# One outer loop around both expert loops of TensorE, 0/1 products in line between them

### What is the reference?

```python
for e in range(E):                      # first layer, x is (3072, 384)
    mask = expert_idx == e
    h = np.maximum(x[mask] @ w1[e], 0.0)
    out[mask] = gate_w[mask, None] * (h @ w2[e])
...
do_compute = x @ w_skip > 0             # second layer, on the output of the first
e_idx = np.argmax(xc @ w_gate, axis=1)  # xc = x[do_compute]
...
out[do_compute] = xc + y                # y: the same expert computation, scaled by the gate
```

### What was edited?

TensorE's two loops over experts stand in one outer loop of two passes. In its first pass each inner loop makes one empty pass, and then the work before the first layer is done; in the second pass both layers run, with the end of the first layer and the 0/1 products in line between the two inner loops. Twelve products of zeros are added ahead of the 0/1 products. VectorE writes the 0/1 matrices before it computes the gates. SyncE pads the second expert's area early, and loads the residual's rows straight into their own tile; VectorE, not ScalarE, waits for them. The bodies of the units are only moved.

```diff
-        def over_experts(engine, m, unit, before_units=None):
+        def over_experts(engine, m, unit, real=None):
 
 
             small_size, large_size = SIZES[m]
-            if before_units is None:
+            if real is None:
                 engine.wait_ge(plan_ready[m], 1)
-            with engine.Fori(0, E if before_units is None else E + 1) as e:
-                entry = e + 1 if before_units is None else e
+            with engine.Fori(0, E if real is None else in_range(real * (E - 1) + 1, 1, E)) as e_loop:
+                entry = e_loop + 1 if real is None else in_range(e_loop + real, 0, E)
+                e = e_loop if real is None else entry
 ...
-                        settle(engine)
-                if before_units is not None:
-                    settle(engine)
-                    with engine.If(e < 1):
-                        before_units()
                         settle(engine)
                 settle(engine)
 ...
                 pad(0)
+                if m == 1:
+                    pad(1)
 ...
                 sp.sem_inc(f["residual"], 1)
-                sp.wait_ge(f["xt"], KD)
-                sp.wait_ge(pads_in[1], 16)
+                sp.wait_ge(pads_in[1], 32)
+                sp.wait_ge(f["residual"], 2)
                 for k in range(MIXED_SLOTS):
                     sp.wait_ge(row_sent[k], rows_there)
                 settle(sp)
-                sp.dma_start(xs[:], rows_at(0, 3)).then_inc(rows_again, 16)
+                sp.dma_start(resid[:], rows_at(0, 3)).then_inc(rows_again, 16)
 ...
                             load_w1(1, e_next)
-                            pad(e_next)
+                            with sp.If(e > 0):
+                                pad(e_next)
 ...
-            for m in range(2):
-                s, g = fs[m], gs[1]
 ...
+            def first_layer_rows():
+
+                pe.wait_ge(plan_ready[0], 1)
+                settle(pe)
+                keep_warm(bank_a, JUNK_B[0])
+                take_mixed(0)
+                settle(pe)
+                keep_warm(bank_y, JUNK_C)
+
+            def end_first_layer(s=fs[0], g=gs[1]):
+
+                last = total_units(pe, 0)
+                turn_rows(last, EARLY_PARTS, 2)
+                turn_rows(last, LATE_PARTS, KD)
+                pe.wait_ge(s["x_lo"], KD * last + KD)
+                pe.wait_ge(fs[1]["xs_first"], 16)
+                settle(pe)
+                for kd in range(KD):
+                    for slot in range(SLOTS):
+                        pe.matmul(ps_take[kd][:, slot * P:(slot + 1) * P], xs[:, slot, kd * P:(kd + 1) * P], ident[:],
+                                  is_transpose=True, start=(slot == 0), stop=False, skip_group_check=True)
+                rank(g, last + 1, MIXED_SLOTS, ps_rank_u, ps_count_u)
+                settle(pe)
+                for i in range(12):
+                    pe.matmul(ps_take[0][:, 0:SLOTS * P], zeros[:], ones[:].rearrange("p (o x) -> p o x", o=1).to_broadcast((P, SLOTS, P)),
+                              start=False, stop=False, skip_group_check=True)
+
+            def second_layer_rows():
+
 ...
+                pe.wait_ge(plan_ready[1], 1)
+                settle(pe)
 ...
-                if m == 0:
-                    def first_rows():
 ...
-                    over_experts(pe, 0, unit_mixed, first_rows)
 ...
-                def first_rows(s=s):
 ...
-                over_experts(pe, 1, unit_rows, first_rows)
+            with pe.Fori(0, 2) as real:
+                over_experts(pe, 0, unit_mixed, real)
+                settle(pe)
+                with pe.If(real > 0):
+                    end_first_layer()
                     settle(pe)
+                    second_layer_rows()
                     settle(pe)
+                over_experts(pe, 1, unit_rows, real)
+                settle(pe)
+                with pe.If(real < 1):
+                    first_layer_rows()
+                    settle(pe)
 ...
                             act.wait_ge(s["row"], SLOTS * u + 3)
-                            act.wait_ge(rows_again, 16)
                             act.activation(resid[:], xs[:], ACT.Copy).then_inc(s["residual"], 1)
 ...
-            def place_rows(ch, u, rows_first=True):
-
-
-                g = gs[1]
+            def make_gates(ch, u):
+
                 nt = MIXED_SLOTS
                 total = cols[:, 2, 0:nt]
-                dve.wait_ge(g["exp"], u + 1)
+                dve.wait_ge(gs[1]["exp"], u + 1)
                 ch.link(dve.tensor_reduce(total, expd[:, 0:nt, :], AX.X, ALU.add))
                 ch.link(dve.tensor_scalar(total, total, 1e-9, None, ALU.add))
                 ch.link(dve.reciprocal(row_send[:, :, GATE], total))
-                if rows_first:
-                    dve.wait_ge(fs[0]["row"], MIXED_SLOTS * u + 7)
+
+            def place_late(ch, u):
+
+                g = gs[1]
+                nt = MIXED_SLOTS
+                dve.wait_ge(g["onehot"], u + 1)
+                dve.wait_ge(g["rank"], u + 1)
+                ch.link(dve.tensor_tensor(slot_e[:, 0:nt, :], ps_rank_u, next_slot[:].to_broadcast((P, nt, E)), ALU.add))
+                ch.link(dve.tensor_tensor(slot_e[:, 0:nt, :], slot_e[:, 0:nt, :], onehot_b[:, 0:nt, :], ALU.mult))
+                ch.link(dve.tensor_reduce(cols[:, 3, 0:nt], slot_e[:, 0:nt, :], AX.X, ALU.add))
+                for slot in range(nt):
+                    dve.tensor_scalar(placed[:, slot, :], position[:], cols[:, 3, slot:slot + 1], None, ALU.is_equal).then_inc(late_placed, 1)
+                make_gates(ch, u)
+                dve.tensor_scalar(slot_idx[:, 0:nt], cols[:, 3, 0:nt], BIG, None, ALU.add).then_inc(g["slot"], 1)
+                ch.link(dve.tensor_tensor(next_slot[:, 0, :], next_slot[:, 0, :], ps_count_u[:, 0, :], ALU.add))
+
+            def place_rows(ch, u):
+
+
+                g = gs[1]
+                nt = MIXED_SLOTS
+                make_gates(ch, u)
+                dve.wait_ge(fs[0]["row"], MIXED_SLOTS * u + 7)
                 dve.wait_ge(g["onehot"], u + 1)
 ...
                     pick_rows(ch, last)
-                    place_rows(ch, last, rows_first=False)
-                    for slot in range(MIXED_SLOTS):
-                        dve.tensor_scalar(placed[:, slot, :], position[:], cols[:, 3, slot:slot + 1], None, ALU.is_equal).then_inc(late_placed, 1)
+                    place_late(ch, last)
                     make_plan(ch, 1)
 ...
                     dve.wait_ge(s["residual"], u + 2)
+                    dve.wait_ge(rows_again, 16)
```

More of the change, by code:

```diff
@@ L1063, in _ @@
             pe.wait_ge(gate_in, 32 * KD)
-            for m in range(2):
-                s, g = fs[m], gs[1]
-                def take_mixed(next_u, s=s):
-                    pe.wait_ge(s["xs_first"], 16 * (next_u + 1))
-                    pe.wait_ge(s["xs_second"], 16 * (next_u + 1))
-                    for kd in range(KD):
[L1073 to L1137, removed]
-                if m == 0:
-                    def first_rows():
[L1141 to L1146, removed]
-                    over_experts(pe, 0, unit_mixed, first_rows)
[L1149 to L1153, removed]
-                    settle(pe)
[L1155 to L1177, removed]
-                def unit_rows(e, u, size, j, small, larges, s=s):
-                    we, slots = e + E, size // P
-                    wait_split(pe, we, 1)
-                    for kf in range(KF):
-                        if kf >= 3:
-                            pe.wait_ge(s["h_lo"], KF * u + kf - 2)
-                        expand_mixed(size, kf, u)
-                    wait_split(pe, we, 2)
-                    pe.wait_ge(s["row"], SLOTS * u + 3)
-                    for slot in range(slots):
-                        for kf in range(KF):
-                            if slot == 0:
-                                pe.wait_ge(s["h_lo"], KF * u + kf + 1)
-                            ins = contract_rows(slot, kf)
-                        ins.then_inc(s["y"], done(size, slot))
-                        if slot == 0:
-                            take_rows(u + 1)
-                def add_late(slot, kd, part, s=s):
-                    return pe.matmul(ps_take[kd][:, 0:SLOTS * P], part[:, slot, kd * P:(kd + 1) * P], placed[:, slot, :],
-                                     start=False, stop=(slot == MIXED_SLOTS - 1 and part is late_lo), skip_group_check=True)
-                def first_rows(s=s):
-                    for slot in range(MIXED_SLOTS):
-                        pe.wait_ge(late_placed, slot + 1)
-                        pe.wait_ge(late_split, slot + 1)
-                        if slot < MIXED_SLOTS - 1:
-                            for kd in range(KD):
-                                add_late(slot, kd, late_hi)
-                        pe.wait_ge(late_done, slot + 2)
-                        for kd in range(KD):
-                            if slot == MIXED_SLOTS - 1:
-                                add_late(slot, kd, late_hi)
```

(116 more changed lines are left out.)

### Where does the old version spend its time?

How to read it: one execution, slowest core, us unless ns; L and a number is a source line. 1 busy time by engine, 2 the same in 40 slices (tenths; PEclk the granted TensorE clock), 3 DMA queues, 4 the chain that set the end, 5 groups by cost and what they waited for, 6 DMA issues and landing times.

```text
span 661.7 us, 15544 instructions
## 1 busy us (share of the span) xinstructions
PE 622.9 (94%) x4919; PEld 584.4 (88%) x4920; DVE 429.1 (65%) x929; ACT 313.6 (47%) x526; POOL 179.7 (27%) x218
## 2 busy tenths in 40 slices
PE   7999999999459999999999999995989999999997
PEld 6888888888359999999999999994989999999997
DVE  6887998989538484756565665745655556447752
ACT  3576677776223444343434343432643535436640
POOL 8322225434540013313131415054211010111111
PEclk9999999999769999999999999997999999999999
DMA  9999968651237072736252645512577455465610
GB/s 154 148 201 205 212 125 170 144 116 57 91 132 257 7 272 66 253 95 218 76 211 75 230 142 167 205 57 96 164 269 233 137 192 168 142 236 179 207 37 25
DMA packets 145114, 102.08 MB, mean 154 GB/s; under 512 B 106319, under 2 KB 135994, under 8 KB 145072
## 3 DMA queue, kind: packets, MB, share of 16 engines
q1 hardware_dynamic: 137904, 88.81, 50.1%
q0 software_dynamic: 7168, 12.73, 5.3%
HBM read 80.26 MB, written 30.68 MB: 168 GB/s over the span
## 4 chain that ended last, share of the span: by engine, by line
PE 79%; DVE 10%; issue 5%; DMA 3%; ACT 1%; POOL 1%; SPq 1%; DVEq 0%; POOLq 0%
PE bank_a L1084 7%; PE bank_a L1085 7%; PE bank_a L1086 7%; PE banks_y L1095 4%; PE banks_y L1094 4%; PE banks_y L1093 4%; PE bank_b L870 2%; PE bank_b L1084 2%; PE banks_y L948 2%; PE bank_b L1085 2%; PE bank_b L1086 2%; PE banks_y L940 2%; PE banks_s L927 2%; PE banks_s L1106 2%; PE bank_b L1093 2%
## 5 line engine op out<-in xcount | busy, mean ns | idle before, releaser
L1555 DVE TENSOR_TENSOR w_lo<-raw_w,w_hi 128x768 fp32r<-128x768 f32 x128 | 115.0, 951 | 32.7 <-ACT w_hi L1243 32.7
L1243 ACT ACTIVATE w_hi<-raw_w 128x768 fp32r<-128x768 f32 x128 | 99.1, 836 | 9.9 <-issue 9.9
L1084 PE MATMUL bank_a<-x_hi,w_hi 128*128 128x384 f32 (+2 forms) x288 | 97.7, 339 | 1.7 <-DVE x_lo L1892 0.7
L1085 PE MATMUL bank_a<-x_lo,w_hi 128*128 128x384 f32 (+2 forms) x288 | 95.4, 331 | 0.0
L1086 PE MATMUL bank_a<-x_hi,w_lo 128*128 128x384 f32 (+2 forms) x288 | 95.3, 331 | 0.0
L748 POOL DMA_INDIRECT sorted_rows<-row_send,slot_idx x32 | 34.0, 1062 | 186.0 <-DVE slot_idx L1881 178.5
L758 POOL DMA_INDIRECT out<-row_send,out_idx x24 | 24.4, 1016 | 167.3 <-DVE row_send L1950 154.0
L1084 PEld LDWEIGHTS bank_a<-x_hi,w_hi 128*128 128x128 f32 x288 | 54.1, 188 | 6.8 <-issue 4.1
L1452 ACT ACTIVATE h_hi<-bank_a 128x384 fp32r<-128x384 f32 (+1 forms) x48 | 21.6, 450 | 72.5 <-PE bank_a L1086 72.5
L1085 PEld LDWEIGHTS bank_a<-x_lo,w_hi 128*128 128x128 f32 x288 | 54.2, 188 | 0.6
L1086 PEld LDWEIGHTS bank_a<-x_hi,w_lo 128*128 128x128 f32 x288 | 54.1, 188 | 0.7
(11 more groups left out here) (299 smaller groups left out, 1530.5 us busy)
## 6 DMA issues: line engine op xcount, KB each, us to landing
raw_w<-in_moe_w SPq DMA_DIRECT2D x30, 1536.0 KB, 7.4
sorted_rows<-pad_row SPq DMA_DIRECT2D x9, 582.0 KB, 3.9
raw_f<-in_f_logit SPq DMA_DIRECT2D x32, 144.0 KB
raw_k<-in_k SPq DMA_DIRECT2D x32, 144.0 KB, 3.9
raw_q<-in_q SPq DMA_DIRECT2D x32, 144.0 KB, 4.3
raw_v<-in_v SPq DMA_DIRECT2D x32, 144.0 KB, 3.7
xs<-sorted_rows SPq DMA_DIRECT2D x10, 388.0 KB, 3.8
xs<-sorted_rows SPq DMA_DIRECT2D x6, 582.0 KB, 4.5
```

The source lines that it names most:

```text
L1084: pe.matmul(bank, hi, x_hi[:, kd, 0:size], start=(kd == 0), stop=False)
L1085: pe.matmul(bank, hi, x_lo[:, kd, 0:size], start=False, stop=False)
L1243: act.activation(w_hi[:, sl, :], raw_w[:, sl, :], ACT.Copy).then_inc(w_split_hi, 1)
L1555: dve.tensor_tensor(w_lo[:, sl, :], raw_w[:, sl, :], w_hi[:, sl, :].bitcast(F32), ALU.subtract).then_inc(w_split_lo, 1)
```

### What were the times without the change?

| | before |
|---|---|
| median of 3 runs | 664.01 us (663.56 to 666.5) |
| the profiled execution's own time | 663.45 us |
| its span | 661.7 us |
| TensorE busy (matmul) | 622.9 us, 94% |
| TensorE weight load busy | 584.4 us, 88% |
| VectorE busy | 429.1 us, 65% |
| ScalarE busy | 313.6 us, 47% |
| GpSimd busy | 179.7 us, 27% |
| DMA | 102.08 MB, mean 154 GB/s |
| chain that ended last, by engine | PE 79%, DVE 10%, issue 5%, DMA 3% |

### What was expected?

TensorE was taken to set the time in both expert layers, so the start of its expert work counts. 664.0 + 6.7 (first layer) - 3.3 (second) = 667.4, lifted to 667.8 us by a possible cold jump back; range 661.5 to 674.

### Did it help?

The kernel now needs 4.0% more time.

The changed kernel took 692.17 us (median of 4 runs, 690.17 to 692.81) against 664.62 us before in the same session: 27.5 us more, a ratio of 1.0404 with a 95% interval of 1.0379 to 1.0429. The profiled execution has a span of 690.5 us, 28.8 us above the 661.7 of before.

What follows compares the result with a forecast made beforehand.

Steps and rivals of the forecast that it cites:

- the walk: TensorE's empty pass over both layers: 5 to 9 us of jumps and value loads added, first layer starts 5 to 8 later.
- Nothing later gives it back: First layer on TensorE: 0.5 us of waiting is all the slack, so the start's delay of 5 to 8 us stays.
- a chance, worth 0.4 us: Jump back over both layers may find its code gone (4 us or more); lifts the likeliest time from 667.4 to 667.8.
- Between the layers: Second layer's start on TensorE: with products in line, they end and the first unit begins 5 to 6 us earlier.
- the cap: Second layer's second turn of rows, limited by its load: at about 479 instead of 482.43, 3.3 us kept (2 to 6).
- The way to the other side: TensorE's longer walk runs largely ahead, 3 us lost, second layer keeps its full 6 us: about 661 us.

### Why the direction was right and the size wrong

The forecast was 667.8 us, slower by 3.8, in a range that ended 10 us above the time before. The kernel became slower by 27.5 us (692.17 against 664.62).

**The main cause.** TensorE's first pass of the outer loop does no work and jumps over the code of both layers (the walk). The walk became longer, and after it TensorE's code for both layers no longer stayed resident: parts had to be read again, and each reading stood in TensorE's way. With the outer loop taken away and all else of the change kept, the kernel took 667.09 us, so the loop costs 25.1 us. With the outer loop alone put into the old kernel it took 687.38 us, 23.0 above. The trace counts 33 packets of code where there were 24. In one run with two of three products removed from the second layer's units, which are not run before 466 us, there were 23 packets, no jump back or first jump was slow, and the first layer began 8.8 us earlier than in the changed kernel.

**Where the 28.8 us of the span went.** By starts on TensorE: 12.5 us before the first layer's first product (8.9 by the longer walk, the rest by the jump back, 3.79 us). 7.0 us more inside the first layer: 33 matmuls at a mean clock of 0.60 in 7.72 us, where 50 had fitted into 7.66 us, then a jump of 3.84 us that showed as 2.9 us idle and a clock of 0.89 after it. Then 4.0 us came back between the layers. 3.6 us went between the first product and the second turn of rows (TensorE transposes the rows of the next unit), 8.9 us between that and the second unit (a jump of 7.68 us that showed as 7.2 us idle, and half the clock after both waits), and 0.8 us in the rest.

**The walk: right mechanism, too small.** The forecast had the first pass over both layers delay the start of the first layer by 5 to 8 us with under 0.5 us of slack. It named the right jumps. The first rows were turned 8.9 us later, since the second layer had two slow jumps in the walk (1.42 and 5.73 us), where the sum went by one of 4.62 us, as between the layers, and perhaps a second.

**"Nothing later gives it back", and nothing later was added: the step that failed.** That the code might have to be read again was in the sum as a chance, worth 0.4 us, and for the jump back only. It happened at three places (3.79, 3.84 and 7.68 us), and two were missing from the forecast altogether. Of the 25.1 us of the outer loop some 16 are left when the longer walk's 8.9 are taken off: an estimate of what reading again and the clock behind it cost, where the sum had 0.4. The rows that tell were there: 24 packets of 16 KB had carried the old program's code, five of them in the walk over the first layer, and three between the layers. Eight in a row now come from 176 to 200 us, and six more follow from 204 to 243 us, by the slow jumps the first ones again. The Trainium skill, in "Runtime: NRT & Kernel Launch", section "Instruction fetch mechanics", gives TensorE's instruction memory as a FIFO of 128 KiB, filled in blocks of 16 KiB. An estimate from these two figures of the page is that eight blocks stay, and the traces agree: from 160 us to the jump back nine packets come in the changed kernel, which reads again, and in the runs that do not, eight at most from 160 us to the end of the first layer (eight with 400 matmuls that never run, seven with the products removed). The same section of the Trainium skill also speaks of only two cache lines (of 32 KiB), with a stall for a taken branch outside a window of two pages; for TensorE the traces of this case do not agree, for before the change the first layer's loop, read in five packets, jumps back in 0.25 us at most and reads no packet in all its later passes.

**The clock behind the holes was not in the sum.** The forecast counted idle time only. The long idle times were followed by stretches at half the clock (products 0.32 us apart, not 0.17), which is 3.0 us in the first unit alone: its first block and the turns after it took 7.72 us, and 4.73 us in the run with products removed, where TensorE had not been kept waiting.

**Between the layers: half right.** The gain was forecast at 5 to 6 us and measured at 4.0, in the changed kernel and without the outer loop alike: the 0/1 products started 2.2 us after the ranks (the products that place the first layer's last rows), not 6.3, and took 4.5 us at full clock, not 6.6. The first unit then waited 2.6 us: VectorE's plan for the second layer came at 480.63 us, 0.3 us after the last product, and TensorE's own reading of it and the loop's branches took until 482.9. That this gain would be capped by the load of the next rows was right, but the cap was set at 3.3 us kept, and nothing was kept: rows at 482.83 without the outer loop, 482.43 before. The load comes behind the residual's, which is issued after ScalarE's copy in the fourth block, and 6.2 us of SyncE's own instructions lie between the two; counted from the unit's first product it left 2.1 us later than behind the old padding (13.3 and 11.2 us), and landed more slowly (4.59 and 3.01 us). With everything but the outer loop and the products' place in line, the kernel took 669.19 us, 4.8 above. The products in line with the old order of padding and residual, and no outer loop, were not run, so whether the 4.0 us can be kept stays open.

**The way to the other side** that was named, a walk running ahead of time, did not come: the longer walk was longer than forecast.

### What carries over to other kernels?

An empty first pass that brings code in early pays only as long as everything it walks over, and what runs until it is needed, stays resident; count the packets on the instruction queue and the branches above 1 us before two such loops are joined. Where one stretch of code follows another, putting it in line gets it for less: here 4.0 us were gained without any walk, before a late load took them back. A transfer moved behind a later event delays all that the same queue issues after it, and that queue's own instructions with it (6.2 us here), so look at what stands behind it and not only at who needs it.

### What did the runs show of the hardware?

- The branches of TensorE's loops and Ifs that were not slow took 0.07 to 0.37 us, mostly 0.2, at any distance that was tried; back over a loop with 400 matmuls in it that never run it took 0.25 us at most. The slow ones, all where packets of code came, most often took 3.3 to 7.7 us, and 1.4 to 2.9 us in five cases.
- A jump does not read all it passes over: a block of 280 and one of 400 matmuls that never run both added two packets of 16 KB (26 in place of 24).
- The same jump over the second layer's large unit took 1.50 us where the code was being read for the first time in order, and 7.68 us where the walk had been over it before and, from 243.4 us on, one packet alone (at 485.8) had been read.
- The cause that a view names for a wait can be one that had ended: the 4.4 us before the first unit are put down to VectorE's low parts of weights, while TensorE's queue was in the branch of 3.79 us from 203.4 to 207.2 and then in its own loads and branches up to the first product.
- A queue's own instructions take time that no wait shows: SyncE needed 6.2 us from one issue to the rows' load two issues on, with no semaphore to wait for.
